# The attention tail chunk: a product over 64 rows in place of 128 zero-padded rows

### Which function is being tuned?

```python
def _attn_ref(q, k, v):
    B, H, S, D = q.shape                 # 4, 8, 576, 64
    scores = np.matmul(q, k.transpose(0, 1, 3, 2)) / np.sqrt(D)
    mask = (pos[:, None] // 64) >= (pos[None, :] // 64)
    scores = np.where(mask, scores, -1000000000.0)
    scores = scores - np.max(scores, axis=-1, keepdims=True)
    attn = np.exp(scores)
    attn = attn / (np.sum(attn, axis=-1, keepdims=True) + 1e-09)
    return np.matmul(attn, v)
```

### What does the change do?

The product with v takes only the rows that a chunk has: 128 for the first four, 64 for the tail. The zeroing of `pT`'s upper tail partitions is dropped, and so is TensorE's wait for GpSimd's memsets ahead of the first head. The padding of v and the number of matmuls stay as they are.

```diff
                 for k in pieces:
                     c, q0, q1 = PV[k]
+                    rows = min(P, S - c * P)
                     half = int(q1 > 256)
...
-                    last = mm(ps[:, OUTB + half, q0 - 256 * half:q1 - 256 * half], v_sb[:, j % 2, c, cols],
-                              pT[:, i % 2, at + q0:at + q1], start=(c == 0), stop=(c == (1, CH - 1)[half]))
+                    last = mm(ps[:, OUTB + half, q0 - 256 * half:q1 - 256 * half], v_sb[0:rows, j % 2, c, cols],
+                              pT[0:rows, i % 2, at + q0:at + q1], start=(c == 0), stop=(c == (1, CH - 1)[half]))
                     if k in (2, 6):
                         last.then_inc(pv_done, 1)
 
             pe.wait_ge(const_done, 2)
             pe.wait_ge(aug_set, 1)
-            pe.wait_ge(pool_set, 2)
             head_max(0, (0, 1, 2, 3))
...
             vec.memset(rows.bitcast(F32), 0.0).then_inc(aug_made, 1)
-            vec.memset(pT[TAIL:P, :, P_AT[CH - 1]:P_AT[CH]], 0.0)
             vec.memset(negm[:, :, :].bitcast(F32), 0.0)
```

### Where does the old version spend its time?

How to read it: one execution, slowest core, us unless ns; L and a number is a source line. 1 busy time by engine, 2 the same in 40 slices (tenths; PEclk the granted TensorE clock), 3 DMA queues, 4 the chain that set the end, 5 groups by cost and what they waited for, 6 DMA issues and landing times.

```text
span 771.0 us, 13312 instructions
## 1 busy us (share of the span) xinstructions
PE 742.6 (96%) x4026; PEld 655.8 (85%) x4027; DVE 477.1 (62%) x849; ACT 348.0 (45%) x673; POOL 183.2 (24%) x211
## 2 busy tenths in 40 slices
PE   5999999998999999999999999999999999999994
PEld 4888888887999999999999998778888788888883
DVE  8788888886686847769487797522223745453261
ACT  4677777776643506253350442212124644343250
POOL 3245555453200000000020000233323232323231
PEclk9999999999999999999999999999999999999998
DMA  5667666451000010100101061176100175341000
GB/s 158 207 200 209 211 213 209 156 168 42 25 0 1 1 42 1 42 1 1 42 0 42 16 259 42 42 257 262 41 32 28 41 272 220 142 145 39 17 24 9
DMA packets 43061, 74.39 MB, mean 96 GB/s; under 512 B 10061, under 2 KB 20470, under 8 KB 43012
## 3 DMA queue, kind: packets, MB, share of 16 engines
q1 hardware_dynamic: 38676, 64.30, 24.8%
q0 software_dynamic: 4336, 9.47, 3.5%
HBM read 65.31 MB, written 10.57 MB: 98 GB/s over the span
## 4 chain that ended last, share of the span: by engine, by line
PE 93%; DVE 3%; ACT 2%; issue 1%; ACTq 0%; DMA 0%; POOL 0%; DVEq 0%; POOLq 0%
PE ps L788 21%; PE ps L790 21%; PE ps L789 21%; PE ps L740 11%; PE ps L719 3%; PE ps L720 3%; PE ps L694 3%; PE ps L934 2%; PE ps L778 2%; PE ps L697 2%; PE ps L855 1%; ACT we_hi L1212 1%; DVE ksq L1366 0%; PE ps L705 0%; DVE negm L1284 0%
## 5 line engine op out<-in xcount | busy, mean ns | idle before, releaser
L740 PE MATMUL ps<-pT,v_sb 128*128 128x320 f32 (+4 forms) x448 | 105.7, 365 | 0.0
L740 PEld LDWEIGHTS ps<-pT,v_sb 128*128 128x128 f32 x448 | 77.3, 193 | 11.8 <-issue 0.6
L788 PE MATMUL ps<-we_hi,hT_hi 128*128 (+1 forms) x176 | 73.3, 417 | 2.0 <-DVE o_sb L1739 1.3
L788 PE MATMUL ps<-we_hi,xgT_hi 128*128 (+1 forms) x176 | 70.4, 400 | 1.5 <-issue 1.5
L789 PE MATMUL ps<-we_lo,xgT_hi 128*128 (+1 forms) x176 | 69.6, 395 | 0.0
L790 PE MATMUL ps<-we_hi,xgT_lo 128*128 (+1 forms) x176 | 69.6, 395 | 0.0
L789 PE MATMUL ps<-we_lo,hT_hi 128*128 (+1 forms) x176 | 69.4, 394 | 0.0
L790 PE MATMUL ps<-we_hi,hT_lo 128*128 (+1 forms) x176 | 69.3, 394 | 0.0
L1233 ACT ACTIVATE hT_hi<-ps 128x512 fp32r<-128x512 f32 x44 | 26.1, 598 | 94.4 <-PE ps L934 50.5
L788 PE MATMUL ps<-xm_k_hi,wk_hi 128*128 128x384 f32 x192 | 65.2, 340 | 1.9 <-DVE ksq L1426 1.6
L788 PE MATMUL ps<-ksq_hi,wv_hi 128*128 128x384 f32 x192 | 66.0, 344 | 0.7 <-DVE yT L1461 0.7
(11 more groups left out here) (257 smaller groups left out, 1679.0 us busy)
## 6 DMA issues: line engine op xcount, KB each, us to landing
we_raw<-w SPq DMA_DIRECT2D x12, 2048.0 KB, 12.1
qk_raw<-qkT SPq DMA_DIRECT2D x32, 576.0 KB, 3.8
v_sb<-v SPq DMA_DIRECT2D x16, 320.0 KB, 4.9
inv<-inv_scratch SPq DMA_DIRECT2D x32, 144.0 KB, 4.2
y_scratch<-ytok SPq DMA_DIRECT2D x6, 768.0 KB, 3.4
wk_raw<-w_k SPq DMA_DIRECT2D x8, 256.0 KB, 4.9
wv_raw<-w_v SPq DMA_DIRECT2D x8, 256.0 KB, 4.5
wr_raw<-w_r SPq DMA_DIRECT2D x4, 256.0 KB, 5.4
```

The costliest lines, as they stand in the source:

```text
L740: last = mm(ps[:, OUTB + half, q0 - 256 * half:q1 - 256 * half], v_sb[:, j % 2, c, cols], pT[:, i % 2, at + q0:at + q1], start=(c == 0), s ...
L788: mm(dst, a_hi, b_hi, start=(k == 0), stop=False)
```

### What were the times without the change?

| what | before |
|---|---|
| time, median of 3 runs | 773.59 us (772.7 to 773.82) |
| profiled execution: time, span | 772.7 us, 771.0 us |
| TensorE matmul busy, weight load busy | 742.6 us (96%), 655.8 us (85%) |
| VectorE, ScalarE, GpSimd busy | 477.1, 348.0, 183.2 us |
| chain that ended last | PE 93%, DVE 3%, ACT 2% |
| product with v (L740): matmuls, busy | 448, 105.7 us; weight loads 77.3 us |
| TensorE busy from 21 to 60, 60 to 100 and 100 to 150 us | 39.0, 40.0 and 50.0 us; granted clock 1.00 |
| GpSimd memset of `v_sb` (L508) | starts at 1.53 us, takes 1.16 us |
| first matmul (L694) | starts at 5.65 us, waits for ScalarE's cast (L1106) |

### What was expected?

The prediction took TensorE to set the pace through attention, with VectorE leading the chain only in the first microseconds. Nothing changed in the heads and 0.19 us went at the start: 773.59 - 0.19 = 773.4 us, range 772.3 to 780.0.

### What happened to the run time?

Change in run time: +1.2%.

| | before | after |
|---|---|---|
| time, median | 773.39 us (772.7 to 773.82, 4 runs) | 782.27 us (781.35 to 782.84, 4 runs) |
| profiled execution: time, span | 772.7 us, 771.0 us | 782.88 us, 781.1 us |
| TensorE matmul busy, weight load busy | 742.6, 655.8 us | 753.4, 657.2 us |
| product with v: matmuls, weight loads busy | 105.7, 77.3 us | 113.0, 77.0 us |
| first matmul of the MLP (L788) | 196.7 us | 207.0 us |

The kernel became slower: the ratio is 1.0115, with a 95% interval of 1.0103 to 1.0128, or +8.9 us. The two profiled executions differ by 10.2 us, a little more than the medians, and the last row of the table puts all of it into the attention: the MLP starts 10.3 us later and the program ends 10.1 us later. Behind it nothing new comes in; granted clocks are the same (0.993 and 0.994 over the span).

A forecast was written before the change was run, and what follows sets the result against it.

The forecast's parts named there:

- That the shapes could mix for nothing: Heads, tail's product with v: no loss from mixing shapes; at 128-to-64-column changes matmuls start 30 and 60 ns apart, overlapped.
- What 69 rows could stand for: Tail's weight loads: 69 rows take 191 ns and 128 rows 192 ns, so fewer rows buy little.
- The strongest rival: Heads: changes of height stop TensorE's pipeline, 64 x 0.1 = 6.4 us, 779.8 us; chance about one in three.
- The load time: Heads, tail's product on 64 rows: the weight load stays near 190 ns.
- these 190 ns bound a 64-column matmul: Heads, tail's product: the weight load's time, near 190 ns, is what bounds a matmul of 64 columns.
- The start: Kernel's first microseconds, VectorE's chain of waits: 0 to -0.19 us, part perhaps lost because TensorE's first matmul waits for ScalarE.
- The dropped zeroing and its gap: Start, VectorE: zeroing of pT's tail goes, 0.14 us on the chain plus 0.05 us of issue, 0.19 us together.
- The dropped wait on GpSimd: Start, TensorE: worth nothing, as GpSimd's memset ended at 2.69 us and the first matmul started at 5.65 us.

### Why was the prediction wrong?

**The main cause.** The tail's product on 64 rows changes the height of TensorE's operands from 128 to 64 rows and back once per head, and around each such visit the weight loads and matmuls no longer overlap as they do between equal heights. One visit costs 0.32 us in the trace (from the last 192-column matmul before the tail to the next head's first matmul it is 0.62 us in place of 0.30). Over the attention, from the second head's first score load to the MLP's first load, that makes 184.8 us in place of 175.4; in the last three head-to-head distances, where TensorE also waits for ScalarE, nothing is lost. The medians differ by 8.9 us. With the tail on 65 rows, the 65th filled with zeros, the kernel took 774.15 us against 774.08 of the one before. With the tail's 64-row product cut into two halves, the kernel took 7.8 us more than the same order on 128 rows with one visit per head, and 19.1 us more with two visits per head, for the same number and shapes of 64-row matmuls; in the traces' attention it is 9.1 and 18.1 us.

**That the shapes could mix for nothing (the step that failed).** The prediction put the change of height at no cost: it read from the trace that where the output falls from 128 to 64 columns the matmuls stay 30 and 60 ns apart, and took rows to be like columns. They are not. In the kernel before, the loads go from 128 columns to 64 and back without a hole (start us, us, what; no idle time is marked):

```profile
100.99 0.19 PEld L720 LDWEIGHTS ps<-aug 69*128 69x128 f32 x1
101.10 0.14 PEld L719 LDWEIGHTS ps<-hi 128*64 128x64 f32 x1
101.19 0.14 PEld L720 LDWEIGHTS ps<-aug 69*64 69x64 f32 x1
101.25 0.19 PEld L694 LDWEIGHTS ps<-aug 69*128 69x128 f32 x1
```

Going to 64 rows stops the loader for 0.23 us, and a visit costs 0.32 us. The trace of before had no matmul of 64 rows in the attention on which to rest the step.

**What 69 rows could stand for (the load's time, not the stop).** The prediction took a load's time from a row of 69 rows. For the stop such a row says nothing: the kernel before mixes 69-row and 128-row operands at every pair of score matmuls without a hole, and 65 rows were free too. The jump in cost lies between 65 and 64. The Trainium skill (TensorEngine Tiling (Array Packing), Tiling Modes) lists a row tiling of 64 rows and states that changing the mode drains TensorE. For rows the runs fit that: free at 65, 8.9 us at 64 with one visit per head, and twice the cost in the trace with two. They show the cost, not a draining itself.

**The strongest rival and its price (named, but too cheap and too unlikely).** The prediction did name the case that rows stop the pipeline where columns don't. It gave it one chance in three, at 0.1 us for each of 64 changes, 6.4 us, 779.8 us. Measured it was 8.9 us over 64 changes, 0.14 us each (0.16 by the trace of one visit), which took the time out of the range. The price was picked as half of the latency of about 0.2 us read from a 247 ns matmul of 64 columns. Had each change been priced at the whole latency, the range would have reached 773.4 + 64 x 0.2 = 786.2 us and held the time.

**The load time (right, and without consequence).** The tail's weight load was expected to stay near 190 ns whatever its rows; it took 184 ns. Half the rows give nothing back. That these 190 ns bound a 64-column matmul was misread: in the product's stream the loads start 0.11 us apart in places, since they overlap one another.

**The start (right in sign, too large).** The dropped zeroing and its gap were priced at 0.19 us. VectorE's first cast began 0.13 us earlier, and only 0.05 us of it were left at the first row maxima that TensorE waits for; that is too little for any median here to show. The dropped wait on GpSimd was worth nothing, as forecast: its memset had long ended.

What stays open: the runs show that the cost goes with the changes of height, not what TensorE does in that time. The loader's hole of 0.23 us before the 64-row loads and the one of 0.07 us behind them would look the same if TensorE first had to finish what is under way and if it merely didn't load such weights in advance, and no run tells the two apart. No run goes down without coming back either, so 0.14 us for each change is the half of a visit and not measured by itself. Nor was a height of 32 rows tried.

### What carries over to other kernels?

Don't cut a short last chunk of the contraction down to 64 rows inside a dense stream of full-height matmuls: the upper rows of zeros cost nothing that could be won back here (128 rows took 774.08 us, 65 rows 774.15 us), while each visit to 64 rows and back cost about 0.3 us. If 64-row work is unavoidable, put it together, since the cost came per visit and not per matmul. And when a change brings in a shape that the profile has not shown yet, price its worst case at the full latency that the rows show (0.2 us for each change here, which would have covered it), and don't borrow the price from the other axis.

### What did the runs show of the hardware?

- A height of 65 rows between heights of 128: free (774.15 against 774.08 us). A height of 64 rows: 8.9 us over 32 visits, 0.28 us a visit on average; 0.34 us from head to head in the dense part of the attention (5.90 in place of 5.56 us).
- The same change in columns is free in the trace: loads of 69*64 and 128*64 follow those of 128 columns without a hole, 0.06 to 0.11 us from start to start. The Trainium skill (TensorEngine Tiling (Array Packing), Tiling Modes) lists 64-column tilings as modes too, whose change drains; if these matmuls of 64 output columns ran in such a mode, the trace does not agree.
- Two more 128-row loads and matmuls of 32 columns per head cost 6.5 us, 0.20 us a head or 0.10 us for each pair, though one load is recorded with 190 ns: in this stream loads overlap one another.
- The cost grows with the visits. With the tail's product in two halves, one visit per head cost 7.8 us by the medians and two cost 19.1 us, which looks like more than twice as much; over the attention of the profiled executions it was 9.1 and 18.1 us, and at one head 0.32 and 0.63 us. The runs on 128 rows from which the 7.8 us are counted ranged from 778.56 to 781.98 us, wide enough to explain the gap.
